# A triangular inverse without the product for its turned seed, cut in two shares for the first three chunks

### What is the reference?

```python
for t in range(S):                                   # 768 steps, 32 heads of 40
    y[:, :, t] = einsum('bhd,bhde->bhe', rt, state)
    Sa = einsum('bhde,bhe->bhd', state, at)
    state_decay = state * wt[:, :, None, :] - einsum('bhd,bhe->bhde', Sa, bt)
    state = state_decay + einsum('bhd,bhe->bhde', vt, kt)
x = y.transpose(0, 2, 1, 3).reshape(B * S, H * D)    # 3072 x 320
h = maximum(maximum(x @ w1, x @ w2), x @ w3)         # 320 -> 768
x = h @ w_out                                        # 768 -> 320
g = mish(x @ w_in)                                   # 320 -> 2048
out = g @ w_out2                                     # 2048 -> 320
```

### What does the change do?

- n_b is now cast from nf after the diagonal was added (by GpSimd, for the first chunk by VectorE), on ScalarE behind the copy of x_b. The mask of the first level gets the identity added, so t holds the identity too, and the product for XT starts its bank afresh at level 0; the product that put the turned seed into that bank is left out.
- For the chunks below EARLY = 3, seed, t and g work in two shares of four pairs of heads each; the second share has banks 5, 6 and 7, and each share has its own count on the semaphores.
- On VectorE the last of the three maxima of parts 2, 3 and 4 is put behind the mask of the next level.

```diff
+EARLY = 3
+        def shares(g):
+            return (slice(0, NPP // 2), slice(NPP // 2, NPP)) if g < EARLY else (slice(0, NPP),)
+        SECOND = {P_T: 5, P_X: 6, P_XT: 7}
+        def of_share(bk, i):
+            return bk if i == 0 else SECOND[bk]
+        def through(n, per):
+            return n + min(n, EARLY * per)
+        def upto(per, n, g, i):
+            return through(n, per) + i + 1
+        BEHIND = (2, 3, 4)
...
                     halves(m)
+                    if n == LEVELS[0]:
+                        done(pool.tensor_tensor(m[:, :], m[:, :], eye_b[:, :], ALU.add))
...
-                if kind == "n":
-                    pool.wait_ge(n_ok, g + 1)
+                if kind == "n" and g > 0:
+                    pool.wait_ge(e_n, g + 1)
                     pool.tensor_tensor(nf[:, :, :], nf[:, :, :], wide(eye), ALU.add).then_inc(a_ok, 1)
...
                 if kind == "seed":
-                    tiles(P_X, xt_b, eyes(eye_b), start="first").then_inc(p_x, 1)
-                    tiles(P_XT, eyes(eye_b), xt_b, start="first")
+                    for i, pps in enumerate(shares(g)):
+                        tiles(of_share(P_X, i), xt_b, eyes(eye_b), start="first", pairs=pps).then_inc(p_x, 1)
                 if kind == "t":
                     pe.wait_ge(n_ok, g + 1)
-                    pe.wait_ge(e_x, NX * g + 1 + k)
-                    tiles(P_T, n_b, x_b).then_inc(p_t, 1)
+                    for i, pps in enumerate(shares(g)):
+                        pe.wait_ge(e_x, upto(NX, NX * g + k, g, i))
+                        tiles(of_share(P_T, i), n_b, x_b, pairs=pps).then_inc(p_t, 1)
                 if kind == "g":
+                    for i, pps in enumerate(shares(g)):
+                        pe.wait_ge(e_t, upto(NL, NL * g + k, g, i))
+                        pe.wait_ge(e_xt, upto(NL, NL * g + k - 1, g, i) if k else through(NL * g, NL))
+                        if k < NL - 1:
+                            tiles(of_share(P_X, i), xt_b, t_b, start="none" if k else "first", pairs=pps).then_inc(p_x, 1)
+                        tiles(of_share(P_XT, i), t_b, xt_b, start="none" if k else "first", pairs=pps).then_inc(p_xt, 1)
...
-                if kind == "n":
-                    act.wait_ge(e_n, g + 1)
+                if kind == "seed":
+                    for i, pps in enumerate(shares(g)):
+                        act.wait_ge(p_x, upto(NX, NX * g, g, i))
+                        copy(x_b[:, pps, :], pt(of_share(P_X, i))[:, pps, :]).then_inc(e_x, 1)
+                if kind == "seed":
+                    act.wait_ge(a_ok, g + 1)
                     copy(n_b[:, :, :], nf[:, :, :]).then_inc(n_ok, 1)
...
                     nc.vector.tensor_tensor(nf[:, :, :], pt(P_T), wide(lower), ALU.mult).then_inc(e_n, 1)
+                    if g == 0:
+                        dve.wait_ge(e_n, 1)
+                        nc.vector.tensor_tensor(nf[:, :, :], nf[:, :, :], wide(eye), ALU.add).then_inc(a_ok, 1)
                 if kind == "t":
...
+                    for i, pps in enumerate(shares(g)):
+                        dve.wait_ge(p_t, upto(NL, NL * g + x, g, i))
+                        nc.vector.tensor_tensor(t_b[:, pps, :], pt(of_share(P_T, i))[:, pps, :], wide(level_mask[x])[:, pps, :],
+                                                ALU.mult).then_inc(e_t, 1)
+                if kind == "t" and x in BEHIND and unit_of(g) is not None:
+                    maximum(unit_of(g), x, 2)
...
-                if kind == "h" and j > 0:
+                if kind == "h" and j > 0 and not (j == 2 and m in BEHIND and u < UNITS - 1):
+                    maximum(u, m, j)
```

More of the change, by code:

```diff
@@ L211, in unit_of @@
             return (g - 1) // 2 - 1 if g % 2 and g >= 3 else None
+        BEHIND = (2, 3, 4)
+        assert all(PREP[FILLED[m] + 1] == ("t", m) for m in BEHIND)
         def ends(g):
@@ L261, in schedule @@
             run("store", UNITS - 1, 0)
-        NC_FIRST, NC_ALL, NZERO = 11, 45, 2
+        NC_FIRST, NC_ALL, NZERO = 11, 46, 2
         @block.sync
@@ L483, in _, with tiles @@
         def _(pe):
-            def tiles(bk, lhs, rhs, n=C, start="each", passes_on=False):
+            def tiles(bk, lhs, rhs, n=C, start="each", passes_on=False, pairs=slice(0, NPP)):
                 o, final = pt(bk), None
-                for pp in range(NPP):
+                for pp in range(pairs.start, pairs.stop):
                     for rr in HALF:
-                        fresh = start == "each" or (start == "first" and pp == 0)
+                        fresh = start == "each" or (start == "first" and pp == pairs.start)
                         final = nc.tensor.matmul(o[rr, pp, 0:n], lhs[rr, pp, :], rhs[rr, pp, 0:n], start=fresh,
@@ L534, in prepare @@
                     pe.wait_ge(x0_ok, g + 1)
-                    pe.wait_ge(e_x, NX * g)
+                    pe.wait_ge(e_x, through(NX * g, NX))
                     pe.wait_ge(e_yt, g)
-                    tiles(P_X, xt_b, eyes(eye_b), start="first").then_inc(p_x, 1)
-                    tiles(P_XT, eyes(eye_b), xt_b, start="first")
+                    for i, pps in enumerate(shares(g)):
+                        tiles(of_share(P_X, i), xt_b, eyes(eye_b), start="first", pairs=pps).then_inc(p_x, 1)
                 if kind == "t":
                     pe.wait_ge(n_ok, g + 1)
-                    pe.wait_ge(e_x, NX * g + 1 + k)
-                    tiles(P_T, n_b, x_b).then_inc(p_t, 1)
+                    for i, pps in enumerate(shares(g)):
+                        pe.wait_ge(e_x, upto(NX, NX * g + k, g, i))
+                        tiles(of_share(P_T, i), n_b, x_b, pairs=pps).then_inc(p_t, 1)
                 if kind == "g":
[L544 to L548, removed]
+                    for i, pps in enumerate(shares(g)):
[4 more added lines that the diff above has]
+                        tiles(of_share(P_XT, i), t_b, xt_b, start="none" if k else "first", pairs=pps).then_inc(p_xt, 1)
                 if kind == "x0":
-                    pe.wait_ge(e_xt, NL * (g + 1))
-                    tiles(P_X, xt_b, eyes(eye_b), start="first").then_inc(p_x, 1)
+                    pe.wait_ge(e_xt, through(NL * (g + 1), NL))
+                    tiles(P_X, xt_b, eyes(eye_b), start="first").then_inc(p_x, len(shares(g)))
                 if kind == "r":
                     pe.wait_ge(a_ok, g + 1)
-                    pe.wait_ge(e_x, NX * g + NL + 1)
+                    pe.wait_ge(e_x, through(NX * g + NL + 1, NX))
                     tiles(P_T, nf, xf).then_inc(p_r, 1)
@@ L563, in prepare @@
                     tiles(P_X, xt_b, rl_b, start="none")
-                    tiles(P_X, yt_b, t_b, start="none").then_inc(p_x, 1)
+                    tiles(P_X, yt_b, t_b, start="none").then_inc(p_x, len(shares(g)))
                 if kind == "ak":
@@ L600, in chain @@
                     pe.wait_ge(e_z, g + 1)
-                    pe.wait_ge(e_x, NX * (g + 1))
+                    pe.wait_ge(e_x, through(NX * (g + 1), NX))
                     pe.wait_ge(e_bt, g + 1)
@@ L703, in run @@
             def run(kind, g, x):
-                if kind == "n":
-                    act.wait_ge(e_n, g + 1)
+                if kind == "seed":
[4 more added lines that the diff above has]
+                    act.wait_ge(a_ok, g + 1)
                     copy(n_b[:, :, :], nf[:, :, :]).then_inc(n_ok, 1)
-                if kind == "seed":
-                    act.wait_ge(p_x, NX * g + 1)
-                    copy(x_b[:, :, :], pt(P_X)).then_inc(e_x, 1)
                 if kind == "g":
                     if x < NL - 1:
[L712 to L715, removed]
+                        for i, pps in enumerate(shares(g)):
+                            act.wait_ge(p_x, upto(NX, NX * g + 1 + x, g, i))
+                            copy(x_b[:, pps, :], pt(of_share(P_X, i))[:, pps, :]).then_inc(e_x, 1)
+                    for i, pps in enumerate(shares(g)):
+                        act.wait_ge(p_xt, upto(NL, NL * g + x, g, i))
+                        copy(xt_b[:, pps, :], pt(of_share(P_XT, i))[:, pps, :]).then_inc(e_xt, 1)
                 if kind == "yt":
@@ L719, in run @@
                 if kind in ("x0", "c"):
-                    act.wait_ge(p_x, NX * g + NL + (1 if kind == "x0" else 2))
-                    copy(xf[:, :, :], pt(P_X)).then_inc(e_x, 1)
+                    act.wait_ge(p_x, through(NX * g + NL + (1 if kind == "x0" else 2), NX))
+                    copy(xf[:, :, :], pt(P_X)).then_inc(e_x, len(shares(g)))
                 if kind == "bt":
@@ L869, in run @@
                     nc.vector.tensor_tensor(nf[:, :, :], pt(P_T), wide(lower), ALU.mult).then_inc(e_n, 1)
+                    if g == 0:
+                        dve.wait_ge(e_n, 1)
+                        nc.vector.tensor_tensor(nf[:, :, :], nf[:, :, :], wide(eye), ALU.add).then_inc(a_ok, 1)
                 if kind == "t":
                     if g == 0:
-                        dve.wait_ge(s_const, NC_FIRST + 6 * (x + 1))
```

(11 more changed lines are left out.)

### Where does the old version spend its time?

One profiled execution on the slowest core, in us unless ns is written; L12 is line 12 of the kernel. 1 busy time (PEld: TensorE's weight loads), 2 busy tenths in 40 slices (PEclk: granted clock), 3 DMA queues, 4 the chain that ended last, 5 costly groups with the idle time before them and its releaser, 6 DMA issues.

```text
span 1177.4 us, 50439 instructions
## 1 busy us (share of the span) xinstructions
PE 1135.9 (96%) x22388; PEld 1069.0 (91%) x22388; DVE 548.1 (47%) x962; ACT 613.1 (52%) x1492; POOL 624.8 (53%) x703
## 2 busy tenths in 40 slices
PE   6779899999999999999999999999999999999999
PEld 6668899999999999998999999999999999999898
DVE  5666534634544544543553463463454454443120
ACT  2545565455456455455555546536645645545535
POOL 7544755357257247346356445635725734634747
PEclk7889999999999999999999999999999999999999
DMA  5434433134142233333332323313314233221322
GB/s 151 125 103 145 118 92 111 49 104 119 42 118 78 85 101 84 94 90 82 99 97 75 105 62 103 112 47 102 110 53 114 81 87 98 81 56 45 83 59 68
DMA packets 111063, 106.77 MB, mean 91 GB/s; under 512 B 51712, under 2 KB 93952, under 8 KB 110848
## 3 DMA queue, kind: packets, MB, share of 16 engines
q1 hardware_dynamic: 110848, 103.56, 31.0%
HBM read 95.65 MB, written 3.93 MB: 85 GB/s over the span
## 4 chain that ended last, share of the span: by engine, by line
PE 90%; DVE 4%; POOL 2%; ACT 1%; DMA 1%; issue 1%; SPq 0%; DVEq 0%; ACTq 0%; POOLq 0%
PE bank L623 35%; PE bank L491 20%; PE bank L671 15%; PE bank L650 6%; PE bank L508 3%; PE bank L515 3%; PE bank L569 2%; PE bank L531 2%; PE bank L597 2%; PE bank L521 2%; DVE t_b L874 2%; DMA room<-wo 1%; ACT x_b L701 0%; DVE room L939 0%; DMA room<-wi 0%
## 5 line engine op out<-in xcount | busy, mean ns | idle before, releaser
L478 POOL TENSOR_TENSOR wl<-room,wh 128x320 fp32r<-128x320 f32 x264 | 244.2, 928 | 49.4 <-ACT wh L701 46.2
L468 POOL TENSOR_TENSOR gl<-room,gh 128x256 fp32r<-128x256 f32 x192 | 146.4, 764 | 161.0 <-ACT room L800 160.3
L874 DVE TENSOR_TENSOR t_b<-bank,level 128x512 bf16<-128x512 f32 x120 | 82.5, 687 | 238.7 <-PE bank L491 236.5
L474 POOL TENSOR_TENSOR hl<-room,hh 128x256 fp32r<-128x256 f32 x72 | 62.0, 861 | 234.5 <-ACT hh L701 234.5
L701 ACT ACTIVATE wh<-room 128x320 fp32r<-128x320 f32 x264 | 123.9, 470 | 101.0 <-PE bank L671 47.3
L701 ACT ACTIVATE x_b<-bank 128x512 bf16<-128x512 f32 x120 | 71.7, 598 | 145.0 <-PE bank L491 144.2
L800 ACT ACTIVATE gh<-bank 128x256 fp32r<-128x256 f32 x192 | 73.7, 384 | 100.9 <-PE bank L623 100.2
L671 PE MATMUL bank<-wh,gh 128*128 128x320 f32 x384 | 121.9, 317 | 0.0
L623 PE MATMUL bank<-x_hi,w_hi 128*128 128x256 f32 x648 | 117.9, 290 | 1.6 <-DVE x_hi L930 1.4
L671 PE MATMUL bank<-wl,gh 128*128 128x320 f32 x384 | 118.3, 308 | 0.0
L671 PE MATMUL bank<-wh,gl 128*128 128x320 f32 x384 | 118.2, 308 | 0.0
(11 more groups left out here) (124 smaller groups left out, 2618.3 us busy)
## 6 DMA issues: line engine op xcount, KB each, us to landing
room<-wo SPq DMA_DIRECT2D x264, 160.0 KB, 2.2
st<-bk SPq DMA_DIRECT2D x24, 512.0 KB, 4.1
dec<-wdec SPq DMA_DIRECT2D x24, 260.0 KB, 3.9
ak<-a_in SPq DMA_DIRECT2D x48, 128.0 KB, 4.1
r<-rv_in SPq DMA_DIRECT2D x24, 256.0 KB, 2.5
v<-rv_in SPq DMA_DIRECT2D x24, 256.0 KB, 2.9
tv<-vt_in SPq DMA_DIRECT2D x48, 80.0 KB, 2.6
vu<-vt_in SPq DMA_DIRECT2D x48, 80.0 KB, 2.8
```

The lines of the kernel that those rows point to most:

```text
L468: pool.tensor_tensor(gl[:, n % M2 % GT, :], gr[:, n % GR, :], gh[:, n % M2 % GT, :], ALU.subtract).then_inc(gl_ok, 1)
L474: pool.tensor_tensor(hl[:, m, :], h_t[:, (u * M1 + m) % HR, :], hh[:, m, :], ALU.subtract).then_inc(hl_ok, 1)
L478: pool.tensor_tensor(wl[:, n % WS, :], wr[:, n % WR, :], wh[:, n % WS, :], ALU.subtract).then_inc(wl_ok, 1)
L874: nc.vector.tensor_tensor(t_b[:, :, :], pt(P_T), wide(level_mask[x]), ALU.mult).then_inc(e_t, 1)
```

### How long did it take before?

| | |
|---|---|
| time, median of three | 1179.68 us |
| profiled execution: its own time, its span | 1179.59 us, 1177.4 us |
| TensorE matmuls busy | 1135.9 us, 96% |
| TensorE weight loads busy | 1069.0 us, 91% |
| VectorE busy | 548.1 us, 47% |
| ScalarE busy | 613.1 us, 52% |
| GpSimd busy | 624.8 us, 53% |
| share of TensorE in the chain that ended last | 90% |

### What did the forecast say?

TensorE was taken to set the end, and the round of mask, product, copy, product the first 100 us or so. Gains of 2 + 1.5 + 2.4 + 3, about 9 us, gave 1171 us, range 1164 to 1177.5.

### What happened to the run time?

The kernel now needs 1.0% less time.

The changed kernel took 1165.91 us (median of four runs, 1164.22 to 1168.71) against 1178.96 us of the kernel before beside it: a ratio of 0.990, 95% interval 0.988 to 0.9919. It is 13.1 us faster; the spans of the two profiled executions, 1177.4 and 1164.3 us, differ by as much.

What follows compares the result with a forecast made beforehand.

Steps and rivals of the forecast that it cites:

- The start's sum: First three inverses: two shares give 2.4 us in the first and 1.5 us each in the second and third.
- The product's term: 21 later chunks: leaving out the turned seed's 16 matmuls (0.25 us each chunk, 5.3 us) gains 2 us.
- The step that failed: Later chunks: n_b ends near 618.0, about when the first level's product began before, so the quarter microsecond becomes a wait.
- the half that was taken: Later chunks where ScalarE is not behind: about half of the left-out product's time stays as gain.
- The maxima's term: VectorE's later maximum: shortens TensorE's waits for masks, at most 4.3 us, taken as 1.5 us.
- The strongest way to the other side: n_b late in every chunk: TensorE stands 0.5 us in 21 chunks, 10 us against 5.3 saved; 1182 us; slower 0.06.

### Why was the prediction right in direction and range, and too small?

The forecast was 1171 us in a range of 1164 to 1177.5, from a sum of about 9 us; the gain was 13.1 us. **The main cause is the pair of both large parts**, the first three inverses worked in two shares and the product for the turned seed left out. With all inverses whole the kernel took 1171.81 us, with the turned seed's product put back 1169.92 us, with both undone 1177.81 us beside 1177.78 us before, and with the full change 1165.91 us. The shares are worth 5.9 to 7.9 us, the product 4.0 to 6.0 us (the larger figure where the other part is undone), both together 11.9.

**The start's sum came out right, in part by luck.** The step was that halves shorten a round of mask, product, copy, product from 2.91 to an estimated 2.0 us, and that the three first inverses give 2.4, 1.5 and 1.5 us. The round measured 2.01 us, and the kernel was 5.8 us ahead where the third inverse ended, against 5.4; one by one it was 2.7, 0.7 and 2.4. For the first inverse the step holds. Its four rounds fell from 11.62 to 8.43 us at a granted clock of 0.50 in both kernels. The round is a chain of latencies over three engines: filled waits that raised the clock from 0.50 to 0.97 in it shortened it by 0.19 us only. Some 0.8 of the 2.7 us came by the clock, which the prediction left out: the stretch from the last mask to the next chunk's first took 11.39 us instead of 12.21, with the clock at full again from about 31 us on instead of 37. For the second and third inverse the halves weren't the reason. There the lead grew by 3.0 us, but by 2.9 us too with all inverses whole and by 2.5 us with neither large part, and the rounds themselves did not shorten (first to last mask 13.06 to 15.09 us in the second inverse, 12.49 to 12.87 in the third). What gave these 3 us stays open; the later cast of n_b alone gave 0.5.

**The product's term was too small: 2 us were taken of 5.3.** Putting the product back cost 4.0 us, and 6.0 where the shares were missing; in the traces leaving it out saves 0.21 to 0.22 us per chunk, some 4.5 us in 21 chunks. The step that failed said that n_b would be ready only when the first level had begun before, so that a wait would eat what the product frees; where ScalarE is not behind, half was to stay. For odd iterations it was worked out by adding the durations of two ScalarE lines, x_b's and n_b's copy, end to end (0.63 + 0.63 us). In the trace the second of two such neighbours starts 0.47 to 0.50 us after the first, whose line says 0.60. The Trainium skill has this overlap, in "Perfetto Trace Analysis", section "Optimizing Scalar/DVE Operations": of the latency that a profile lists, the write's acknowledgement overlaps with the next instruction; this trace agrees, by 0.10 to 0.13 us. So in odd iterations, where ScalarE is behind, the time from seed to first level fell from 2.00 to 1.82 us: n_b was ready 0.06 us before its use, and the wait that was feared is there, at 0.07 us. In even iterations it fell from 2.00 to 1.75 us, the full 0.25, with n_b ready 0.15 us before its use. There the overlap did not decide: by the summed durations, too, n_b would have been ready 0.05 us before, and the half that was taken had no row behind it.

**The maxima's term was too large: 1.5 us.** With the maxima put ahead of the masks again the kernel took 1166.35 us against 1165.91, runs that overlap. TensorE's waits for the masks from 130 us on were 4.3 us in that kernel and 4.0 in the full change. Most of the 4.3 us was never due to the maxima's place.

**What the prediction left out: the two iterations behind the start**, in which the lead over the kernel before grew by 2.8 us where 0.5 were due from the product. In the first of them the projection's weights come late. The chain of waits has this projection (27 matmuls, TensorE) at the end of that iteration in the kernel before, behind a load of the weights (start us, us, what):

```profile
133.10 3.92 DMA room<-wo
...
138.60 4.94 PE bank L650 x27
```

and in the kernel after:

```profile
132.64 3.17 PE bank L681 x27
```

In the kernel before, 1.95 us of waiting came ahead of it. The windows of that kernel (the granted clock is the third figure from the end) show what followed this wait:

```profile
134.00:138.00 4.00, 2.65 (x35) 2.19 (x33) 2.40 (x5) 0.96 (x3) 0.99 (x2) 1.00 0.58 176
138.00:142.00 4.00, 3.40 (x19) 3.43 (x20) 0.02 (x1) 2.50 (x7) 4.00 (x5) 0.68 0.43 118
```

The clock fell from full (2.4 GHz) to half (1.2 GHz) for part of 138 to 142 us (mean 0.68), and 27 matmuls took 1.8 us longer. In the kernel after TensorE waited in two pieces of 1.46 and 0.64 us, and the clock stayed at 1.00 from 124 to 142 us. The Trainium skill, "TensorE: Matmul & The Clock Gate", section "HAM oscillation — how this bites in real kernels", describes a kernel whose matmuls start at the lower clock behind each of its long waits for a transfer; the trace of the kernel before agrees, with the 4.94 us against 3.17. With all inverses whole that iteration had no gain (a lead of 1.9 us before it, 1.5 behind it) and again one wait, of 3.27 us, and a mean clock of 0.86 and then 0.50 in the 4 us behind it. The eight profiled executions agree on this. In four (one before, one with all inverses whole, one with neither large part, one with the later cast alone) 27 matmuls stood behind one wait of 1.95 to 3.27 us and took 4.75 to 5.07 us. In the other four no wait here was over 1.46 us and the 27 took 3.17 to 3.58 us; one of these is the kernel with filled waits, which has no shares. So the shares gave 2.1 to 2.4 us in this iteration, as the two pairs of kernels that differ by the shares alone show, and 1.5 to 1.9 us of it came by the clock. Why the wait is split with the shares was not tried by itself. The 0.8 us of the second of these iterations also shows in the profiled executions without shares and without the product left out, so neither made them; what did stays open.

**What was feared and did not come.** The strongest way to the other side was that n_b comes late in every chunk and TensorE stands 0.5 us. The full change avoids it since GpSimd adds the diagonal before the cast. With the later cast alone, in the kernel before, where the addition must follow the cast, TensorE did wait, though for gl and not for n_b: 0.48 us were lost in each odd iteration, 1184.06 us in all.

### What carries over to other kernels?

Where a short recurrence of steps goes round several engines and nothing else fills them, cut its operands in two shares: the round fell by 0.9 us to 2.0, though VectorE and ScalarE had more instructions, and a higher clock alone gave 0.2. Where other work stands between the steps, as in the second and third inverse here, the same cut gave nothing that could be measured. On an engine that is busy 99% of a stretch, a product left out is worth its full time in every repetition if its successors' inputs stay ready (here 0.25 us of 0.25 in even iterations and 0.18 in odd ones), so work out that readiness for each kind of iteration, and from the starts of neighbouring lines rather than from their summed durations. A cast that is moved later also moves everything that must follow it: look at who shares its source.

### What did the runs show of the hardware?

- Neighbouring copies on ScalarE overlap in the records: a copy of 512 elements is listed with 0.60 us, and the next one starts 0.47 to 0.50 us after its start. Two half masks on VectorE together take 0.76 us where a whole one takes 0.69.
- TensorE's granted clock was at half from about 14 to 37 us before and to 30 us after the change (to 25 us in the profiled execution with the product put back), in stretches in which matmuls of 64 columns came in short groups with waits between them. The same first inverse ran at 0.97 (14 to 28 us) when matmuls that feed nothing filled the waits.
- In every profiled execution the clock was at 1.00 from 160 us on; before that its mean was 0.87 in the kernel before and with all inverses whole, and 0.93 in the kernel after. Executions of one kernel differ by several us: of ten runs of the kernel with neither large part the quickest took 1173.61 us at a mean clock of 0.988, the slowest two 1182.84 and 1182.87 us at 0.978 and 0.981. Both speak for a difference that arises at the start, but no two traces of one kernel show it.
